# Attention and two gated layers in one kernel: the first job's scores set later, chunk 0's gate earlier, three jobs' key lows on VectorE

**Profile.** One profiled execution on the slowest core, in us unless ns is written; L12 is line 12 of the kernel. 1 busy time (PEld: TensorE's weight loads), 2 busy tenths in 40 slices (PEclk: granted clock), 3 DMA queues, 4 the chain that ended last, 5 costly groups with the idle time before them and its releaser, 6 DMA issues.

```text
span 915.4 us, 15176 instructions
## 1 busy us (share of the span) xinstructions
PE 901.5 (98%) x5288; PEld 795.2 (87%) x5288; DVE 575.8 (63%) x1107; ACT 428.4 (47%) x908; POOL 510.3 (56%) x616
## 2 busy tenths in 40 slices
PE   7999999999999999999999999899999999999998
PEld 7888877787778777877788889899999999999997
DVE  6876756676667666666535524567766577755665
ACT  5777634453445344534323323446544456444442
POOL 6999438666676677668855600346632467313242
PEclk9999999999999999999999999999999999999999
DMA  9844698767689865997538915987777977789744
GB/s 268 232 140 111 187 328 277 243 213 263 204 290 339 266 195 179 318 315 263 210 133 301 327 67 152 359 262 243 261 260 240 318 262 256 238 256 331 243 160 151
DMA packets 82924, 221.08 MB, mean 242 GB/s; under 512 B 7712, under 2 KB 9760, under 8 KB 76960
## 3 DMA queue, kind: packets, MB, share of 16 engines
q1 hardware_dynamic: 82416, 219.38, 72.9%
q10 hardware_dynamic: 432, 0.72, 0.2%
HBM read 165.68 MB, written 50.86 MB: 237 GB/s over the span
## 4 chain that ended last, share of the span: by engine, by line
PE 88%; POOL 1%; DMA 1%; DVE 1%; ACT 0%; issue 0%; POOLq 0%; SPq 0%; ACTq 0%
PE ps_y L1119 20%; PE ps_y L1178 18%; PE ps_h L1102 7%; PE ps_h L1104 6%; PE ps_h L1103 6%; PE ps_a L1149 5%; PE ps_a L1152 5%; PE ps_a L1151 5%; PE ps_a L1081 4%; PE ps_a L1069 4%; PE ps_a L1051 1%; PE ps_a L1049 1%; DMA w_form<-f_split 1%; PE ps_h L1152 1%; PE ps_h L1151 1%; PE ps_h L1149 1%
## 5 line engine op out<-in xcount | busy, mean ns | idle before, releaser
L1119 PE MATMUL ps_y<-g_hi,w_hl 128*128 128x512 f32 (+1 forms) x640 | 188.8, 378 | 0.0
L1178 PE MATMUL ps_y<-b_hi,w_out 128*128 128x384 f32 x672 | 170.9, 335 | 1.5 <-DVE b_lo L1617 1.0
L1119 PEld LDWEIGHTS ps_y<-g_hi,w_hl 128*128 128x128 f32 x640 | 111.9, 189 | 16.2
L1178 PEld LDWEIGHTS ps_y<-b_hi,w_out 128*128 128x128 f32 x672 | 121.3, 188 | 2.4 <-issue 1.3
L1301 ACT ACTIVATE g_f<-ps_h 128x512 f32<-128x512 f32 (+1 forms) x71 | 40.8, 574 | 175.7 <-PE ps_h L1104 175.5
L1119 PE MATMUL ps_y<-g_lo,w_hl 128*128 128x512 f32 (+1 forms) x320 | 118.3, 370 | 0.0
L1178 PE MATMUL ps_y<-b_lo,w_out 128*128 128x384 f32 x336 | 112.3, 334 | 0.0
L1562 DVE SCALAR_TENSOR_TENSOR g_f<-g_f,ps_h 128x512 f32<-128x512 f32 x63 | 43.3, 687 | 108.6 <-ACT g_f L1301 107.8
L1102 PE MATMUL ps_h<-x_hi,w_hl 128*128 128x512 f32 (+1 forms) x284 | 111.5, 393 | 0.0
L1104 PE MATMUL ps_h<-x_lo,w_hl 128*128 128x512 f32 (+1 forms) x284 | 107.6, 379 | 0.0
L1103 PE MATMUL ps_h<-x_hi,w_hl 128*128 128x512 f32 (+1 forms) x284 | 107.2, 378 | 0.0
(11 more groups left out here) (169 smaller groups left out, 1949.3 us busy)
## 6 DMA issues: line engine op xcount, KB each, us to landing
w_form<-f_split SPq DMA_DIRECT2D x168, 256.0 KB, 4.3
w_out<-o_split SPq DMA_DIRECT2D x42, 1024.0 KB, 6.2
w_hl<-w_split SPq DMA_DIRECT2D x30, 1024.0 KB, 7.5
w_split<-w_hl SPq DMA_DIRECT2D x16, 1024.0 KB, 7.7
w_raw<-w_chunks SPq DMA_DIRECT2D x30, 512.0 KB, 5.6
f_split<-stage SPq DMA_DIRECT2D x24, 512.0 KB, 4.3
o_split<-stage SPq DMA_DIRECT2D x24, 512.0 KB, 4.4
k_raw<-kT SPq DMA_DIRECT2D x28, 288.0 KB, 6.5
```

The lines of the kernel that those rows point to most:

```text
L1119: last = nc.tensor.matmul(bank_y(t, k), lhs, rhs, start=(part == 0 and f == 0 and (t > 0 or k % 2 == 0)), stop=(part == 2 and f == NF - 1) ...
L1178: last = nc.tensor.matmul(bank_b(f, b), lhs, rhs, start=AFRESH[f] and d == 0 and p == 0 and part == 0, stop=(d == 1 and p == 1 and part == ...
```

**Old kernel.**

| | before |
|---|---|
| time, median of 3 runs | 916.05 us |
| time of the profiled execution | 917.23 us |
| its span | 915.4 us |
| TensorE (PE) busy | 901.5 us, 98% |
| VectorE (DVE) busy | 575.8 us, 63% |
| ScalarE (ACT) busy | 428.4 us, 47% |
| GpSimd (POOL) busy | 510.3 us, 56% |
| granted clock of TensorE | 1.00 |

**Task.**

```python
# q, k, v: (4, 8, 576, 64)
scores = scale * np.matmul(q, k.transpose(0, 1, 3, 2))
scores = np.where(block_i >= block_j, scores, -1e9)       # blocks of 64
scores = scores - np.max(scores, axis=-1, keepdims=True)
attn = np.exp(scores)
attn = attn / (np.sum(attn, axis=-1, keepdims=True) + 1e-09)
x = np.matmul(attn, v)                                    # to (2304, 512)
h = x @ w_in;   x = (h * (1 / (1 + np.exp(-h)))) @ w_out            # 512 to 2048 to 512
h = x @ w_in2;  y = (h * (1 / (1 + np.exp(-1.702 * h)))) @ w_out2
```

**Patch.** In TensorE's program unit 1 of job 0 moves from place -2 to place 4, behind chunk 1's hidden products and ahead of chunk 0's output, and unit 2 from place 4 to place 8, behind that output and the first batch of transposes; unit 3 stays at place 9. For chunk 0 alone, the tanh on ScalarE moves from place -4 to -8, ahead of the first exponentials (place -7), the gate on VectorE from -3 to -6 and the low part from -1 to -3, ahead of unit 1's maxima. The low parts of the keys of jobs 1, 2 and 3 move from GpSimd to VectorE.

```diff
+SCORED = {{(0, 1): 4, (0, 2): 8}.get(unit, p): unit for p, unit in UNIT.items()}
...
-            done = {"chunks": 0, "parts": 0, "keys": 2}
+            done = {"chunks": 0, "parts": 0, "keys": 2 * FIRST}
...
-                if done["keys"] > 2:
+                if done["keys"] > 2 * FIRST:
...
# GpSimd
-                    if place in PREP[7]:
+                    if place in PREP[7] and late(PREP[7][place]):
                         keys_low(PREP[7][place], 0)
                         keys_low(PREP[7][place], 1)
...
# TensorE
-                    if place in UNIT:
-                        unit(*UNIT[place])
+                    if place in SCORED:
+                        unit(*SCORED[place])
...
# ScalarE
-                if i == 4:
+                if i == (0 if c < 0 else 4):
                     squash(c + 1)
...
# VectorE
-            def first_keys_low(h):
+            def first_keys_low(n, h):
-                dve.wait_ge(s_kh, h + 1)
-                nc.vector.tensor_tensor(k_both[D:P, h, :], raw(0)[1][D:P, h, :], k_both[D:P, h, :].bitcast(F32),
+                dve.wait_ge(s_kh, 2 * n + h + 1)
+                nc.vector.tensor_tensor(k_both[D:P, h, :], raw(n)[1][D:P, h, :], k_both[D:P, h, :].bitcast(F32),
                                         ALU.subtract).then_inc(s_kl, 1)
...
-                if i == 5:
+                if i == (2 if c < 0 else 5):
                     gate(c + 1)
-                if i == 7:
+                if i == (5 if c < 0 else 7):
                     g_low(c + 1)
...
+                for h in range(2):
+                    if place - h in PREP[7] and not late(PREP[7][place - h]):
+                        first_keys_low(PREP[7][place - h], h)
```

More of the change, by code:

```diff
@@ L1652, in _ @@
             queries_low(0, 1)
-            first_keys_low(0)
+            first_keys_low(0, 0)
             for place in range(-STEP, STEP * (NCHUNK - 1)):
@@ L1668, in _ @@
                     if n == 0 and u == 0:
-                        first_keys_low(1)
+                        first_keys_low(0, 1)
                 if place in INVERT:
```

**Effect.** The edit cost 0.89% of the run time.

The changed kernel takes 924.20 us (median of 6 runs, 921.24 to 925.31) against 915.83 us for the kernel before (6 runs, 914.89 to 916.55): the ratio is 1.0089, 95% interval 1.0075 to 1.0103. It is 0.9% slower. The profiled execution took 924.01 us, its span is 922.2 us.

What follows compares the result with a forecast made beforehand. TensorE, busy 98% of the span, was taken to bound the kernel. Gains of 0.1 us (opening) and 0.8 us (GpSimd's weights) less 0.2 us (VectorE) took 0.7 us off 916.05, giving 915.3 us, between 913.9 and 916.7.

Steps and rivals of the forecast that it cites:

- the term for VectorE: In front of the maxima of jobs 1 to 3: six more operations of 1.00 us, 0.2 us charged for new waits.
- three idle times: TensorE's waits in the stretches changed: 1.55 us at 21.93, 0.38 at 24.90, 0.8 near 77; at most 2.7 us to gain.
- The stated way to the other side: Jobs 1 to 3: key lows delay maxima and gates, about 1 us each, opening loses 0.5; 918.5 us; slower chance 0.09.
- the sum: Whole kernel: 0.1 + 0.8 - 0.2 = 0.7 us off 916.05, hence 915.3 us.
- The opening: Job 0's start: chunk 1's products fill the first 1.55 us, unit 3 begins near 27.8 instead of 27.95, 0.1 us gained.
- a new wait of 1.3 us: In front of job 0's unit 3: only three products lie in the 2.4 us until unit 2's exponentials end.
- The 0.8 us for GpSimd's weights: Near 77 us: GpSimd sheds three pairs of 2.97 us, so TensorE's wait for weight low parts goes, 0.8 us gained.

**Why the prediction was wrong.**

The forecast was 915.3 us, no difference; the change made the kernel 0.9% slower, 924.20 us against 915.83.

**The main cause: the key lows of jobs 1 to 3 on VectorE.** With them alone moved the kernel took 923.97 us, ratio 1.0089, as with the whole change (1.0089); with the new opening alone it took 916.16 us, ratio 1.0002. The two key lows of a job stand directly ahead of the maxima and of the queries' low parts, and unit 1 of the job needs those. TensorE waited for them three times, 5.1 us in all, where it had waited 0.2 us.

**The step that failed** was the term for VectorE. The prediction said that VectorE takes six operations of 1.00 us more, that it has gaps, and charged 0.2 us. The size of an operation was right (0.99 and 1.21 us in job 1). The gaps were real too, but not at that place. In the kernel before, the queries' low part was ready 0.4 us before TensorE began unit 1 in job 1 and 0.3 us before it in job 3, and in job 2 TensorE already waited 0.16 us for it. A gap of 1.01 us lies ahead of this stretch, none within it. With the same operations set four places earlier, into the gaps, the three waits came to 1.1 us and the kernel took 916.97 us (ratio 1.0016); set four places later it took 925.52 us (ratio 1.0112). The busy share of VectorE, 63% over the span, tells nothing of this. The list of TensorE's waits did:

```profile
PE ps_a L1049 <- DVE q_mask L1515: 0.2, 1, 0.2
```

It shows a reader without slack, and the prediction, which counted three idle times, left it out.

**The stated way to the other side** was this mechanism, but mis-sized: about 1 us in each of the three jobs and 918.5 us (its terms add up to 918.75). Measured were 1.88, 1.79 and 1.44 us. Two things add to the operations' own time. First, VectorE's operations became longer: the pair of queries' low parts took 1.78 us in job 1 and 1.99 us in job 2, against 1.55 and 1.42 us before, with GpSimd's low parts of the weights running beside them, and a key low took from 0.76 to 1.30 us. The Trainium skill (GPSIMD Engine Reference, § 1. Specifications) says that GpSimd shares its SBUF interfaces with VectorE and contends with VectorE instructions that have two SBUF inputs. The spread of these durations agrees, and so does a later pair of queries' low parts in the kernel before, made with GpSimd idle:

```profile
114.30 1.01 DVE L1515 SCALAR_TENSOR_TENSOR q_mask<-q_raw,q_twice 64x384 fp32r<-64x384 f32 x2
```

It took 1.01 us. That GpSimd's work is the cause in each single case is not shown. Second, other operations on VectorE came late as well: while it prepared job 1, TensorE waited 0.51 us for a normalised row, before job 3 0.26 us, and before job 2 0.39 us for a gate's low part.

**The clock was not in the sum.** Behind the wait of 1.79 us in job 2 the granted clock was 0.61 over the next 4 us, that is, partly at 1.2 instead of 2.4 GHz, and a stretch that takes 3.84 us at the full clock took 5.44 us: 1.6 us lost. Five of six executions had a mean clock of 0.998. With only job 2's key lows on VectorE the same wait of 1.79 us had no fall behind it in the trace; three of five executions had a mean clock of 0.998 (918.79 to 919.33 us), two a whole one (917.95 and 918.13 us). So a wait is paid twice in some executions. How many of the executions with 0.998 had their fall behind these waits stays open, since 18 of 68 executions of the kernel before had 0.998 too. The Trainium skill (TensorE: Matmul & The Clock Gate, § What's actually happening) describes a monitor that gates the clock by how busy TensorE has been. The rows here agree as far as each of the falls seen in the first 100 us begins where a wait of TensorE has just ended; but the wait of 1.88 us in job 1 had none behind it.

**The opening was read rightly in its mechanism, not in its sign.** It was forecast to shift unit 1 to about 22.1 us, unit 2 to 25.3, and unit 3 to 27.8 with a new wait of 1.3 us in front, and to gain 0.1 us. Measured: 21.61, 25.27 and 27.70 us with a wait of 1.22 us. That the later two times agree so well is partly luck: the trace after began its first scores 0.40 us earlier, and a wait of 0.57 us for a normalised row, in front of the first transposes at 24.42, was not forecast. Counted from the first scores, unit 3 came 0.15 us later than before instead of 0.1 us earlier, and the times of the opening alone (ratio 1.0002) show neither a gain nor a loss. The chain of products, maxima and exponentials sets the pace there, not the work between. Filling its first gap only moved the idle time to its last. With the scores later but the gate at its old place, TensorE waited 1.98 us for the gate's low part and the kernel took 917.66 us (ratio 1.0020), with the clock's fall behind that wait in its trace: the earlier gate only pays for the later scores.

**The 0.8 us for GpSimd's weights was hardly a gain.** The wait was in the trace of the kernel before, and it is absent in both traces with the new opening and all key lows back on GpSimd. In the trace before GpSimd had waited 1.41 us for a transfer and began chunk 2 at 20.38 us; in the other two at 18.20 and 18.38 us. A term of the sum was thus most likely read from an accident of one execution. How often the kernel before has this wait stays open, as it was profiled once.

**The sum in the profiled executions.** Waits for the queries' low parts 5.1 - 0.2 = 4.9 us, the other late VectorE operations 0.51 + 0.26 + 0.39 = 1.2 us, the clock 1.6 us, less 0.8 us for GpSimd's weights: 6.9 us, against a difference of the spans of 922.2 - 915.4 = 6.8 us. That it closes so well is partly chance, since the start of the two traces alone differs by 0.40 us. The medians differ by 8.4 us, and the profiled execution of the kernel before, 917.23 us, lies 1.4 us above its median, and that of the changed kernel 0.2 us below its own; that covers the rest.

**What to carry to other kernels.**

Before work is moved to an engine that looks idle, take the place in its program where the work is put, find the next operation behind it that the bottleneck engine reads, and compare when that is ready with when it is read. That slack, 0.4, 0 and 0.3 us in the three jobs here, is what the place can take; gaps ahead of it count for nothing, and moving the same work four places forward took most of the loss away. A wait of 0.2 us on the bottleneck engine is a warning about its producer, and a wait that is seen in one trace alone should not be booked as a gain.

**What the runs showed of the hardware.**

- A wait of TensorE of 1.8 to 2.7 us within dense work can be followed by a fall of its clock from 2.4 to 1.2 GHz that costs another 1.6 us (5.44 us instead of 3.84 for the same work). The traces show a fall behind waits of 1.79 (twice), 1.97, 1.98 and 2.74 us, and none behind waits of 1.79, 1.88 and 2.11 us: the length of the wait alone does not decide it.
- A mean clock of 0.998 is not proof of such a wait: 18 of 68 executions of the kernel before had it, though its one trace shows no fall. With the opening alone, where no wait for VectorE exceeded 0.6 us in the two traces, 22 of 23 executions had 1.000 and one 0.999.
- The same subtraction of 64x576 elements took between 0.76 and 1.30 us on VectorE, mostly with GpSimd at work beside it, and about 1.43 us on GpSimd. A pair of the queries' low parts took 1.01 us with GpSimd idle and 1.42 to 1.99 us in jobs 1 to 3 of the two kernels, with GpSimd at work. The spread of 0.5 us for one operation is more than the slack of 0.4 us or less in the three places of the change.
